# An attention and mixture-of-experts kernel: the opening's order of work, places of tiles and the mean of w_out laid out anew

### What does this kernel compute?

```python
p_packed = sm_attn(p, k, v)
x = sm_attn(q, p_packed, p_packed)          # rows: 4608 tokens x 512
h = x @ w_in
solu = h * softmax(h)
ln = (solu - mean(solu)) / sqrt(var(solu) + 1e-6) * g_ln
x = ln @ w_out
logits = x @ w_gate
e = argmax(logits); out = gate * (relu(x @ w1[e]) @ w2[e])
```

### What does the change do?

The arithmetic stays the same but for the mean of w_out. What is done:

- **Mean.** GpSimd scales chunk k of raw_out by the gains and adds it to a running sum w_sum (sum_rows(k): one scaling at k = 0, a scaling and an addition for the others, all 128x512, each waiting for the one before). TensorE then makes the column sum with one matmul of ones (1/F) by w_sum. g_mean and gains() go.
- **Places.** units[2..3] move to w_out's stretch, so m_even's is free from the start, and m_free has no wait for the first pair. out_hi now waits for packed_raw of all four units. w_out_t moves over raw_in, so out_t waits for in_lo_done of all four. w_sum and w_scaled lie over hbuf, wg_t over zraw: exp_h(0) waits for mean_done, z_raw(0) for gates_turned. PSUM: turn_out uses banks 4 and 6, gates 6 and 7, the mean 4, and m_bank of the first pair is 6, 4, 0, 2.
- **Order.** Each engine's list up to tile 1 is written out: units with their M first, scores(0) before the last m_half pair, then turn_out, turn_a(0), scores(1), up(0), gates_by_expert, out_mean, turn_gates, turn_a(1), gates_mean_, turn_z(0). GpSimd does in_lo first, then sum_rows with probs(0) and probs(1) between, then out_lo with factor(0) and probs(2) between.
- **Units of the second pair** go one tile later (steps 1, 3, 5, 7); scores(9) then goes behind up_hi(8).
- **y_down** replaces down_hi and down_lo: first all 8 high z by high w_out, then 8 low z by high w_out, then 8 high z by low w_out. In tile 0 each waits for the pieces of w_out as they come.
- **DMAs.** Units with their piece of raw_in first, then load_q(0), the four raw_out pieces, load_q(1).

```diff
-        units += [unit_tiles(n, w_at + half + (n - 2) * unit_size) for n in range(2, 4)]
+        units += [unit_tiles(n, w_at + 2 * half + (n - 2) * unit_size) for n in range(2, 4)]
...
-            i, m = t // TPP, t % TPP
-            return (i + 1) * HP + m // 2 if 0 <= t < LAST and m % 2 == 0 and m < 8 else None
+            i, m = t // TPP, t % TPP - (t < TPP)
+            return (i + 1) * HP + m // 2 if 0 <= t < LAST and m % 2 == 0 and 0 <= m < 8 else None
...
+            for u in range(HP):
+                load_unit(u)
+                sp.dma_start(raw_in[:, u, :], w_moe[:, u * CH:(u + 1) * CH]).then_inc(in_raw_in[u], 16)
+            load_q(0)
             for n in range(4):
                 sp.dma_start(raw_out[:, 2 * n:2 * n + 2, :],
...
+            def sum_rows(k):
...
+                if k == 0:
+                    nc.gpsimd.tensor_scalar(w_sum[:], raw_out[:, 0, :], gln[:, 0:1], None, ALU.mult).then_inc(rows_summed, 1)
+                else:
+                    po.wait_ge(rows_summed, k)
+                    nc.gpsimd.tensor_scalar(w_scaled[:], raw_out[:, k, :], gln[:, k:k + 1], None, ALU.mult).then_inc(rows_scaled, 1)
+                    po.wait_ge(rows_scaled, k)
+                    nc.gpsimd.tensor_tensor(w_sum[:], w_sum[:], w_scaled[:], ALU.add).then_inc(rows_summed, 1)
...
+            for n in range(4):
+                in_lo(n)
+            for k in range(3):
+                sum_rows(k)
+            probs(0)
+            for k in range(3, KF):
+                sum_rows(k)
+            probs(1)
+            out_lo(0)
+            out_lo(1)
+            factor(0)
+            out_lo(2)
+            probs(2)
+            out_lo(3)
...
             def out_mean():
-                pe.wait_ge(gains_set, 1)
-                for k in range(KF):
-                    mm = nc.tensor.matmul(ps[:, 6, :], g_mean[:, k, :], raw_out[:, k, :], start=(k == 0), stop=(k == KF - 1))
-                mm.then_inc(mean_done, 1)
+                pe.wait_ge(rows_summed, KF)
+                nc.tensor.matmul(ps[:, 4, :], ones_f[:], w_sum[:], start=True, stop=True).then_inc(mean_done, 1)
...
+            DOWN = [(a, b, k) for a, b in ((0, 0), (1, 0), (0, 1)) for k in range(KF)]
...
+            k_scores(0)
+            k_turn(0)
+            k_pack(0)
+            k_scores(1)
+            k_turn_pp(0)
+            k_turn(1)
+            m_both(0)
+            k_pack(1)
+            k_scores(2)
+            k_turn_pp(1)
+            k_turn(2)
+            m_both(1)
+            k_pack(2)
+            k_scores(3)
+            k_turn_pp(2)
+            k_turn(3)
+            m_both(2)
+            k_pack(3)
+            k_turn_pp(3)
+            scores(0)
+            m_both(3)
+            for k in range(4):
+                turn_out(k)
+            turn_a(0)
+            for k in range(4, KF):
+                turn_out(k)
+            scores(1)
+            up_hi(0)
+            up_lo(0)
+            gates_by_expert()
+            out_mean()
+            turn_gates()
+            turn_a(1)
+            gates_mean_()
+            turn_z(0)
```

The lists of ScalarE and VectorE, from unit 3 on:

```diff
+            in_hi(3); first_m_hi(2); k_pt(3); exp_s(0); first_m_hi(3)
+            out_t(0); out_t(2); a_hi(0); out_t(4); out_t(6); exp_s(1); exp_h(0); gates()
+            out_hi(0); squares(0); a_hi(1); z_hi(0); exp_s(2); out_hi(1); z_raw(0); out_hi(2)
+            copy_lt(0); exp_h(1); out_hi(3); k_exp(HP); k_et(HP); a_hi(2); squares(1); exp_l(0); copy_y(0)
...
+            k_sum(3); k_pp(3); k_lo(3); max_s(0); first_m_lo(2); sum_s(0); first_m_lo(3)
+            out_t(1); out_t(3); a_lo(0); out_t(5); out_t(7); max_s(1); max_h(0)
+            center(0); center(1); sum_s(1); solu(0); row_sum(0); gate_weights(); center(2); center(3)
+            gate_center(); a_lo(1); max_s(2); center(4..7); z_lo(0); max_h(1); k_max(HP); sum_s(2)
+            pick(0); solu(1); row_sum(1); a_lo(2); k_sum(HP); k_pp(HP)
```

More of the change, by code:

```diff
@@ L371, in _ @@
                              ).then_inc(out_raw_in[n], 16)
-            for u in range(HP):
-                load_unit(u)
-            for n in range(4):
-                sp.dma_start(raw_in[:, n, :], w_moe[:, n * CH:(n + 1) * CH]).then_inc(in_raw_in[n], 16)
-            load_q(0)
             load_q(1)
@@ L783, in first_hi @@
                 nc.scalar.activation(W[:, 0, 0, k * CH:(k + 1) * CH], raw_e[:, k, :], ACT.Copy).then_inc(first_hi_done, 1)
-            for t in range(-1, NT):
+            k_exp(0)
+            k_et(0)
+            in_hi(0)
+            k_exp(1)
+            k_pt(0)
+            k_et(1)
+            in_hi(1)
+            first_m_hi(0)
+            k_exp(2)
+            k_pt(1)
+            k_et(2)
+            in_hi(2)
+            first_m_hi(1)
+            k_exp(3)
+            k_pt(2)
+            k_et(3)
+            in_hi(3)
+            first_m_hi(2)
+            k_pt(3)
+            exp_s(0)
+            first_m_hi(3)
+            out_t(0)
+            out_t(2)
+            a_hi(0)
+            out_t(4)
+            out_t(6)
+            exp_s(1)
+            exp_h(0)
+            gates()
+            out_hi(0)
+            squares(0)
+            a_hi(1)
+            z_hi(0)
+            exp_s(2)
+            out_hi(1)
+            z_raw(0)
+            out_hi(2)
+            copy_lt(0)
+            exp_h(1)
+            out_hi(3)
+            k_exp(HP)
+            k_et(HP)
+            a_hi(2)
+            squares(1)
+            exp_l(0)
+            copy_y(0)
+            for t in range(2, NT):
                 u, v = unit_at(t), m_at(t)
@@ L955, in m_lo @@
                 mm.then_inc(m_lo_done, 1)
-            gains()
-            for k in range(1, KF, 2):
-                out_t(k)
             dve.wait_ge(numbers_set, NUMBERS)
@@ L1103, in lead @@
                                         ALU.mult, ALU.add).then_inc(lead_known, 1)
-            for t in range(-1, NT):
+            k_max(0)
+            k_sum(0)
+            k_pp(0)
+            k_max(1)
+            k_lo(0)
+            k_sum(1)
+            k_pp(1)
+            k_max(2)
+            k_lo(1)
+            first_m_lo(0)
+            k_sum(2)
+            k_pp(2)
+            k_max(3)
+            k_lo(2)
+            first_m_lo(1)
+            k_sum(3)
+            k_pp(3)
+            k_lo(3)
+            max_s(0)
+            first_m_lo(2)
+            sum_s(0)
+            first_m_lo(3)
+            out_t(1)
+            out_t(3)
+            a_lo(0)
+            out_t(5)
+            out_t(7)
+            max_s(1)
+            max_h(0)
+            center(0)
+            center(1)
+            sum_s(1)
+            solu(0)
+            row_sum(0)
+            gate_weights()
+            center(2)
+            center(3)
+            gate_center()
+            a_lo(1)
+            max_s(2)
+            for k in range(4, KF):
+                center(k)
+            z_lo(0)
+            max_h(1)
+            k_max(HP)
+            sum_s(2)
+            pick(0)
+            solu(1)
+            row_sum(1)
+            a_lo(2)
+            k_sum(HP)
+            k_pp(HP)
+            for t in range(2, NT):
                 u, v = unit_at(t), m_at(t)
@@ L1384, in m_half @@
                 mm.then_inc(m_product, 1)
-            for k in range(KF):
-                turn_out(k)
-            out_mean()
-            k_scores(0)
-            gates_by_expert()
-            k_turn(0)
-            k_scores(1)
-            turn_gates()
-            k_pack(0)
-            k_turn(1)
-            k_turn_pp(0)
-            k_pack(1)
-            k_scores(2)
-            k_turn_pp(1)
-            gates_mean_()
-            k_turn(2)
-            k_scores(3)
-            k_pack(2)
-            k_turn(3)
-            k_turn_pp(2)
-            k_pack(3)
-            m_half(0, 0)
-            m_half(0, 1)
-            k_turn_pp(3)
-            for u in range(1, HP):
-                m_half(u, 0)
-                m_half(u, 1)
             def products(dst, lhs, k, rhs, cols, first, last):
@@ L1608, in _ @@
                     rank(t - 2)
-                if there(t):
-                    up_hi(t)
-                    up_lo(t)
+                up_hi(t)
+                if late:
+                    scores(t + 1)
+                up_lo(t)
                 if u is not None:
@@ L1625, in _ @@
                 if there(t - 1):
-                    down_lo(t - 1, range(0, 4))
+                    y_down(t - 1, 16, 20)
                 if there(t + 1):
```

193 lines of the change are left out of this document (71 added, 122 removed).

### Where does the old version spend its time?

One profiled execution on the slowest core, in us unless ns is written; L12 is line 12 of the kernel. 1 busy time (PEld: TensorE's weight loads), 2 busy tenths in 40 slices (PEclk: granted clock), 3 DMA queues, 4 the chain that ended last, 5 costly groups with the idle time before them and its releaser, 6 DMA issues.

```text
span 1051.9 us, 19962 instructions
## 1 busy us (share of the span) xinstructions
PE 994.8 (95%) x5708; PEld 797.3 (76%) x5709; DVE 513.2 (49%) x1228; ACT 439.6 (42%) x767; POOL 287.3 (27%) x638
## 2 busy tenths in 40 slices
PE   7658999999999999999989799999999999999994
PEld 4337777777787777877878688888888888888883
DVE  3446666766666666767754632234252523422221
ACT  2344556565565555655562422133142513311220
POOL 1430222322222222245563222122221212221120
PEclk9658999999999999999999899999999999999997
DMA  9212222122232221431114731124161421111110
GB/s 355 81 57 70 91 82 91 31 91 91 91 100 81 68 65 41 146 106 42 40 32 121 280 120 40 50 79 160 42 207 40 158 92 40 40 45 44 40 43 27
DMA packets 64760, 92.63 MB, mean 88 GB/s; under 512 B 42944, under 2 KB 45120, under 8 KB 64704
## 3 DMA queue, kind: packets, MB, share of 16 engines
q1 hardware_dynamic: 55584, 61.96, 18.5%
q0 software_dynamic: 9120, 29.97, 8.4%
HBM read 70.37 MB, written 21.54 MB: 87 GB/s over the span
## 4 chain that ended last, share of the span: by engine, by line
PE 90%; DVE 2%; ACT 2%; issue 2%; POOL 1%; DMA 1%; POOLq 0%; SPq 0%; ACTq 0%; DVEq 0%
PE ps L1417 39%; PE ps L1503 13%; PE ps L1424 8%; PE ps L1482 7%; PE ps L1510 6%; PE ps L1491 3%; PE ps L1453 3%; PE ps L1382 2%; PE ps L1531 2%; PE ps L1339 2%; PE ps L1359 2%; PE ps L1348 1%; POOL w_in L454 1%; PE ps L1301 1%; DMA qb<-y_sorted 1%
## 5 line engine op out<-in xcount | busy, mean ns | idle before, releaser
L1417 PE MATMUL ps<-W,zr 128*128 (+1 forms) x912 | 221.2, 399 | 2.6 <-DVE zr L1145 2.6
L1417 PE MATMUL ps<-W,xr 128*128 (+1 forms) x912 | 219.4, 396 | 2.8 <-POOL small L580 2.8
L1417 PEld LDWEIGHTS ps<-W,zr 128*128 128x128 f32 x912 | 171.4, 191 | 37.4 <-issue 2.8
L1417 PEld LDWEIGHTS ps<-W,xr 128*128 128x128 f32 x912 | 169.5, 189 | 37.3 <-DVE xr L1140 2.8
L1503 PE MATMUL ps<-w_out,zr 128*128 128x512 f32 x576 | 146.8, 405 | 0.0
L1503 PEld LDWEIGHTS ps<-w_out,zr 128*128 128x128 f32 x576 | 102.6, 188 | 29.3 <-issue 6.9
L831 ACT ACTIVATE zr<-ps 128x1024 fp32r<-128x1024 f32 x38 | 39.0, 1026 | 193.5 <-PE ps L1424 193.5
L471 POOL TENSOR_TENSOR small<-half 128x1 f32<-128x1 f32 x78 | 24.1, 309 | 323.7 <-DVE yb L1157 187.0
L1157 DVE TENSOR_SCALAR yb<-ps,gate 128x512 f32<-128x512 f32 x38 | 28.5, 751 | 131.8 <-PE ps L1417 131.7
L1140 DVE TENSOR_TENSOR xr<-ps,xr 128x512 fp32r<-128x512 f32 x39 | 26.9, 691 | 132.8 <-ACT xr L821 131.7
L826 ACT ACTIVATE hbuf<-ps 128x1024 f32<-128x1024 f32 x38 | 38.8, 1021 | 126.2 <-PE ps L1417 126.2
(11 more groups left out here) (224 smaller groups left out, 1493.7 us busy)
## 6 DMA issues: line engine op xcount, KB each, us to landing
raw_e<-w_exp SPq DMA_DIRECT2D x48, 512.0 KB, 5.5
qb<-y_sorted POOLq DMA_DIRECT2D x40, 257.0 KB, 3.0
vb<-v_t SPq DMA_DIRECT2D x16, 640.0 KB, 5.5
kb<-k_t SPq DMA_DIRECT2D x16, 576.0 KB, 4.5
qb<-q_t SPq DMA_DIRECT2D x144, 64.0 KB, 3.3
y_sorted<-pad SPq DMA_DIRECT2D x8, 257.0 KB, 3.7
raw_out<-w_moe SPq DMA_DIRECT2D x4, 512.0 KB, 5.1
raw_in<-w_moe SPq DMA_DIRECT2D x4, 512.0 KB, 14.3
```

The lines of the kernel that those rows point to most:

```text
L1417: mm = nc.tensor.matmul(dst, lhs[:, a, k * P:(k + 1) * P], rhs(b, cols), start=(first and n == 0), stop=(last and n == 2))
```

### How long did it take before?

| | us |
|---|---|
| median of 3 runs (1052.04 to 1053.51) | 1053.02 |
| profiled execution | 1053.62 |
| its span, first to last instruction | 1051.9 |
| TensorE busy | 994.8 (95%) |
| TensorE weight loads | 797.3 (76%) |
| VectorE busy | 513.2 (49%) |
| ScalarE busy | 439.6 (42%) |
| GpSimd busy | 287.3 (27%) |

### Did it help?

The kernel now needs 1.3% less time.

The change took the kernel from 1052.71 us (4 runs, 1052.04 to 1053.51) to **1039.02 us** (4 runs, 1037.98 to 1040.18): ratio 0.9869, 95% interval 0.9854 to 0.9885, so 13.7 us faster. The forecast was 1033.0, the range 1025 to 1042. The profiled execution took 1037.98 us, with a span of 1036.3 against 1051.9 before: 15.6 us less, where the prediction's sum was 20.0. The whole difference between 1036.3 and the span that it forecast, 1031.9, is 4.4 us. By the medians it is 6.0 us (1039.02 against 1033.0), as the profiled execution after was the fastest of its four, 1.0 under the median, and the one before was 0.6 to 0.9 over it. So the result lies inside the stated range but outside the forecast's own -16 to -24 us, next to rival B's -13 and 1040.

What follows compares the result with a forecast made beforehand. TensorE was taken as the bound, saturated from scores(2) at 92.24 us but idle or half-clocked before. Terms -27.3 + 3.0 + 2.6 + 1.2 + 0.5 = -20.0 us gave 1033.0 us from the median 1053.0; range 1025 to 1042.

Steps and rivals of the forecast that it cites:

- rival B: GpSimd's mean becomes the bound, 8 us per 1 us more on a scaling; at 2.0 us each -13, 1040; chance 0.16.
- Steps 1 to 4: Opening until M: keys at 6.2 us, k_scores(1) 14.8, unit period 6.47, scores(0) at 37.0, M complete at 44.7.
- step 3: Unit period 6.47 us if the clock has risen and holds; k_scores(2) at 22.3, k_scores(3) at 28.7.
- Step 5: Between M and the mean: clock put to half after idling, up(0) at 52.0 us, out_mean at 56.6, done 57.6.
- Step 6: GpSimd's sum of rows: scalings 0.8 us, additions 1.19, 16.8 in all, done at 53.6, 3 before out_mean asks.
- Step 7: Behind the mean, from exp_h(0) and gates through turn_z(0): scores(2) starts at 65.0 us against 92.24, -27.3.
- Step 8: Tile 1 afterwards: unit 4 +3.04 us, half clock +2.6, y_down's wait for out_hi(3) +1.2, out_lo(3) at 78.5: 0.
- the prediction's paragraph on locks: Two-input SBUF VectorE work and GpSimd SBUF reads exclude each other; gate_weights and z_lo(0) exposed, may lose 1 us or so.
- the 0.5 us for t = 8: At t = 8 the late scores(9) holds max_s(9) and k_lo(7) on VectorE, delaying m_half(7,0): +0.5 us.
- A: Clock does not fall between M and scores(2): 7.5 us less there, tile 1 1 less; -28, 1025; chance 0.12.
- C: TensorE stays at half rate until tile 1 ends: unit period 8.9 us, +5.6, 1058.6; chance 0.04.
- D: Opening stays bound by loads, so moving work gains only half, -10 us; chance 0.04.

Runs made afterwards that it cites:

- the profile of after: Profiled execution of the changed kernel itself, called after; no edit; 1037.98 us, span 1036.3 us.
- the three: Single edits to the changed kernel: row sum on VectorE 1037.64 us, gates ahead of the mean 1038.11, out_hi(3) ahead of exp_h(1) 1038.55; all combined 1034.09.
- the repetition: The changed kernel run again with no edit, as the mark for the other runs: 1040.3 us, ratio 0.988.

### Why was the prediction right, and which step of it failed?

The order of the opening and its holders were predicted rightly; the size was not. It came out at -13.7 us by the medians and -15.6 by the spans instead of -20.0, and the range held it because it took in most of rival B.

**Steps 1 to 4 held.** The starts of k_scores(1), k_scores(2) and k_scores(3) were 0.2 to 0.3 us behind the forecast, the unit period 6.46 instead of 6.47, scores(0) 0.1 and the end of M 0.5 (45.2 against 44.7) behind. That both parts matter is shown by undoing them: the order of the loads 7.3 us, the place of M's copies 9.3; the prediction had no price of its own for either. What step 3 did not see is that the first rise of the clock differs between executions: scores(0) came at 37.08, 38.65 and 39.49 in profiles of programs whose TensorE work is the same up to there. That it came within 0.1 us of the forecast is in part luck: the profile of after is the earliest of these.

**Step 5 held to 0.5 us:** gates_by_expert ends at 57.0 (56.6), and the clock fell in the idle before turn_out(3), as assumed.

**Step 6 failed.** It said "I take 0.8, between them, as it reads one", and "upper end 1.19, the same width with two inputs". The scaling measured 1.56 us, so 8 x 0.76 + 7 x 0.08 = 6.6 us more in the sum: done at 60.34 instead of 53.6. The 3 us of slack became a wait of 3.34. The bound was wrong, not only the value between the bounds: I had reasoned that one input cannot cost more than two, and no row showed a wide scaling. The Trainium skill's 769 ns for 512 elements (GPSIMD Engine Reference, section 3.1) is for its tight loop and does not hold for this instruction, which took 1.56 us in this trace. This is rival B's mechanism, whose price of 8 us per 1 us held: at 1.56 in place of 0.8 it gives 6.1 of the 6.6, of which 3.34 are left behind the slack. Taking out the scalings gave 4.0 to 5.3 us by the medians and 3.7 in the profile from scores(0) to scores(2), where 3.34 is the wait itself.

**Step 7** took 9.04 us from out_mean to scores(2) against 8.4: 0.6 more.

**Step 8, in part.** out_hi(3) held up y_down for 2.54 us, not 1.2. It stands behind exp_h(1), that behind max_h(1), and that behind z_lo(0) on VectorE, the third row here (timelines of ScalarE, VectorE and GpSimd, after):

```profile
78.27 1.11 ACT L735 ACTIVATE hbuf<-ps,small 128x1024 f32<-128x1024 f32 x1 [1.60 <-DVE small L1045]
...
79.38 1.04 ACT L654 ACTIVATE w_out<-raw_out 128x1024 fp32r<-128x1024 f32 x1
...
74.71 2.39 DVE L1068 TENSOR_TENSOR zr<-zraw,zr 128x1024 fp32r<-128x1024 f32 x1
...
73.64 2.38 POOL L447 TENSOR_TENSOR w_out<-raw_out,w_out 128x1024 fp32r<-128x1024 f32 x1 [6.53 <-ACT w_out L654]
76.00 1.31 POOL L493 TENSOR_SCALAR small<-small 128x1 f32<-128x1 f32 x1
```

z_lo(0), 128x1024 with two inputs from SBUF, took 2.39 us where its group's mean is 1.26, and it overlaps GpSimd's out_lo, 73.64 to 76.02; GpSimd's next instruction, of one column, took 1.31 us. This is the hold on the port that the prediction's paragraph on locks knew ("SBUF — State Buffer" of the Trainium skill, section on the two separate sides; the trace agrees with 2.39 against 1.26). That paragraph named z_lo(0) as an exception "with at most 2 us and slack ahead". The size held (1.1 us); the slack did not, as exp_h(1) and out_hi(3) stand behind it. Moving out_hi(3) alone shows the last link: its wait vanished. That z_lo(0) alone made the wait longer was not tested. Since y_down then needed out_lo(3) 1.4 us before it was there, "out_lo(3) ends just when it is wanted: 0" held only as long as out_hi(3) was the later of the two; it ended at 84.14 us, not 78.5. From scores(2) to scores(3) it is 18.43 us against 18.0 (12.64 before, +3.04 - 1.48 + 2.6 + 1.2): nearly level by luck, as the matmuls at half clock cost 1.3 instead of the 2.6 taken, which makes up for the longer wait.

**The sum.** scores(2) is 4.4 us late (0.5 before, 3.3 waiting, 0.6 behind), tile 1 adds 0.4, and the 0.5 us for t = 8 did not show (from scores(3) to the end 948.43 us against 1051.9 - 104.88 = 947.0 before, which is the 1.48 handed on to tile 2). 4.4 + 0.4 - 0.5 = 4.3 of the 4.4; the rest is rounding. The other 1.6 us of the 6.0 by the medians are the choice of executions that were profiled.

**Rivals.** A, the clock does not fall: it fell. Its price of 7.5 us was too high besides: steps 5 and 7 name 6.5 us and under 4 us of work at half rate, of which the full rate would save about 5 (my estimate). C: the clock rose before unit 2. D: only the wait for the keys, 6.6 us where 6.2 was forecast. B's mechanism took 3.3 us, and its sign, idle in front of the mean released by GpSimd, is in the trace.

### What carries over to other kernels?

A serial chain of many equal instructions on the slowest engine multiplies an unseen price; where no row shows the instruction, its upper bound should not come from the argument that fewer inputs cost less (1.56 us with one tile read, 1.27 with two), and a fused scale-and-add on VectorE (0.75 us for what took 2.83 here) should be weighed first. When work is moved early, ask which buffers it holds as well as when it ends: moving M's copies cost 9 us by a PSUM bank that another stage needs and by what stood behind them in the lists, not by M coming late. Single waits taken away one by one give back a part each, as the next releaser is 1 to 3 us behind. Alone the three gave 2.7, 2.2 and 1.75 us against the repetition, together 6.2, so here they nearly add up.
